# Attention outputs laid out by token, turned on TensorE instead of moved by DMA; third grams ahead of the MLP

## The diff under test

The output matmuls swap operands, so that an output tile is token-major: 128 tokens at the partitions, 48 features of a head in the row, even heads in one PSUM bank and odd heads in another. ScalarE and VectorE copy one bank each into `Y`. `turn_x` transposes `Y` on TensorE (3 transposes of 128x128 for each tile, 12 in a group), and ScalarE and VectorE write the high and low part to `mlpT` from there. The row DMAs and their waits are gone. Units (tile, head) are numbered by token tile first. The grams of group 2 and what reads them go from the MLP's later half in group 0 to its start; the order of VectorE's inverse steps, of `keys` and of TensorE's attention steps moves with them.

```diff
     def unit(n, par, a):
-        return HP * par + NP * n + a
+        t, b = divmod(n, NI // TT)
+        return HP * t + NP * (NI // TT * par + b) + a
...
-                    act.activation(yT2[0:R, B * t:B * t + B, 0, :, chunk(c)], y_at(k)[0:R], ACT.Copy).then_inc(e_yh, 1)
+                def outputs(g, t):
+                    act.wait_ge(yy[2 * t], 2 * (g + 1))
+                    act.wait_ge(yy[2 * t + 1], 2 * (g + 1))
...
+                    act.activation(y_rows(t, 0), y_at(0), ACT.Copy).then_inc(a_y, 1)
+                def x_high(g, n):
+                    act.wait_ge(x_turned, TT * g + n // B + 1)
+                    act.activation(mlpT[:, n, 0].rearrange("p c m -> p (c m)"), x_at(n), ACT.Copy).then_inc(e_xh, 1)
...
+                def outputs(g, t):                      # VectorE, the other parity
...
+                    dve.tensor_copy(y_rows(t, 1), y_at(1)).then_inc(d_y, 1)
+                def x_low(g, n):
+                    dve.wait_ge(e_xh, NI * g + n + 1)
+                    dve.tensor_tensor(mlpT[:, n, 1]..., x_at(n), mlpT[:, n, 0]..., ALU.subtract).then_inc(e_xl, 1)
                 def attention(g):                       # VectorE
                     if ahead:
                         scales(g + 1)
                         lower(g + 1)
+                        fold_steps(3)
                     keys(g, 0, 1)
                     if g == 0:
                         w_in_low()
                     if ahead:
-                        fold_steps(3)
-                    keys(g, 1, 1)
-                    if ahead:
                         fold_steps(2)
                         fold_steps(1)
                         rows_of_t(1)
-                    y_low(g, 0)
+                    keys(g, 1, 1)
                     if ahead:
                         rows_of_t(2)
-                    y_low(g, 1)
+                        rows_of_t(3)
+                    outputs(g, 0)
                     if ahead:
-                        rows_of_t(3)
-                    y_low(g, 2)
-                    y_low(g, 3)
+                        rows_of_t(4)
+                    x_low(g, 0)
+                    x_low(g, 1)
+                    outputs(g, 1)
...
+                    if g + 2 < GROUPS:                  # VectorE, before mlp_max(g, 0)
+                        systems(g + 2)
+                        cross_block(g + 2)
...
+                def turn_x(g, t):                       # TensorE
+                    pe.wait_ge(a_y, TT * g + t + 1)
+                    pe.wait_ge(d_y, TT * g + t + 1)
+                    for n in range(B * t, B * t + B):
+                        for c in range(KD):
+                            last = pe.transpose(x_at(n)[:, c * P:(c + 1) * P], Y[:, n, c * P:(c + 1) * P], ident[:])
+                    last.then_inc(x_turned, 1)
                 def attention(g):                       # TensorE
...
+                    solve_values(g, 2)
+                    solve_values(g, 3)
+                    if g:
+                        pe.wait_ge(seeded, g)
+                    grow(g, 0)
                     pe.wait_ge(a_xk, TT * g + 1)
                     pe.wait_ge(d_xk, TT * g + 1)
                     solve_keys(g, 1)
...
                     take_state(g, 1)
                     pe.wait_ge(a_xk, TT * g + 2)
+                    pe.wait_ge(d_xk, TT * g + 2)
                     if g:
                         output_state(g, 0)
+                    output_state(g, 1)
                     grow(g, 1)
                     pe.wait_ge(masked, 2 * (g + 1))
                     output_inner(g, 0)
                     take_state(g, 2)
+                    output_inner(g, 1)
                     grow(g, 2)
+                    turn_x(g, 0)
+                    output_state(g, 2)
+                    output_inner(g, 2)
                     take_state(g, 3)
+                    output_state(g, 3)
                     grow(g, 3)
                     output_inner(g, 3)
+                    if g + 2 < GROUPS:
+                        grams(g + 2)
 
                 def mlp_up(g, n):
-                    pe.wait_ge(ld_x[t], 16 * PIECES * (g + 1))
+                    pe.wait_ge(e_xl, NI * g + (B if n < B else NI))
                     if n == 3:
                         pe.wait_ge(p_mul, NI * g + 1)
-                    elif n == 2:
-                        pe.wait_ge(e_yl, NC * g + NC)
-                    else:
+                    elif n == 1 and g + 2 < GROUPS:
+                        pe.wait_ge(e_gx, g + 3)
+                        pe.wait_ge(d_gx, 1)
...
                 def mlp(g):
                     mlp_up(g, 0)
+                    turn_x(g, 1)
                     mlp_up(g, 1)
```

More of the change, by code:

```diff
@@ L94, in build @@
         ld_kv = sem("ld_kv"); ld_bet = [sem(f"ld_bet{i}") for i in range(2)]
-        ld_x = [sem(f"ld_x{i}") for i in range(TT)]
         stored = [sem(f"stored{i}") for i in range(2)]
@@ L105, in build @@
         hmm, ltr, x2mm, half_done = sems("hmm ltr x2mm half_done")
-        dve_step, root_done, low_ready, t_ready, td_ready, v_scaled, e_as, e_pt, z_tt, d_tt, d_xk, e_yl = sems("dve_step root_done low_ready t_ready td_ready v_scaled e_as e_pt z_tt d_tt d_xk e_yl")
-        e_gx, e_tb, e_m1, e_tt, a_xk, e_yh, a_od = sems("e_gx e_tb e_m1 e_tt a_xk e_yh a_od")
+        dve_step, root_done, low_ready, t_ready, td_ready, v_scaled, e_as, e_pt, z_tt, d_tt, d_xk, d_y, e_xl, d_od = sems("dve_step root_done low_ready t_ready td_ready v_scaled e_as e_pt z_tt d_tt d_xk d_y e_xl d_od")
+        e_gx, e_tb, e_m1, e_tt, a_xk, a_y, e_xh, a_od, x_turned, d_gx = sems("e_gx e_tb e_m1 e_tt a_xk a_y e_xh a_od x_turned d_gx")
         a_u = [sem(f"a_u{b}") for b in range(B)]; a_s = [sem(f"a_s{b}") for b in range(B)]
@@ L149, in build @@
         St = s1("St", [P, NC + 1, B, NP, D])
-        yT2 = s1("yT2", [P, NI, 2, NP, P], F32R)
+        WY = s1("WY", [P, KD * FF])
         mlpT = s1("mlpT", [P, NI, 2, KD, P], F32R)
@@ L166, in build, with scores_at @@
         w_out_t_sb = XE[:, 0:KD * FF].rearrange("p (c f) -> p c f", c=KD)
-        w_in_raw = yT2[:].rearrange("p n s a m -> p (n s a m)")[:, 0:KD * FF].bitcast(F32).rearrange("p (c f) -> p c f", c=KD)
+        w_in_raw = WY[:].rearrange("p (c f) -> p c f", c=KD)
+        Y = WY[:, 0:NI * DM].rearrange("p (n m) -> p n m", m=DM)
         bank = PS[:, :, :]
         def grams_at(g):
-            first = 4 if g == 1 else 0
+            first = (0, 4, 2)[g]
             return PS[:, first:first + 4, :].rearrange("p k (u j) -> p (k u) j", j=CH)
-        def scores_at(g, par):
-            first = (0 if g else 4) + 2 * par
-            return PS[:, first:first + 2, :].rearrange("p k (u j) -> p (k u) j", j=CH)
+        def scores_at(g):
+            first = 0 if g else 4
+            return PS[:, first:first + 4, :].rearrange("p k (u j) -> p (k u) j", j=CH)
         blocks_at = PS[:, 0:2, :].rearrange("p k (u j) -> p (k u) j", j=BL)
@@ L194, in xk_at, with y_at, y_rows, x_at @@
             return PS[:, 6 + c, :].rearrange("p (b a m) -> p b a m", b=B, m=CH)
-        def y_at(k):
-            return PS[:, 6 + k % 2, :].rearrange("p (b a m) -> p b a m", b=B, m=CH)
+        def y_at(par):
+            return PS[:, 6 + par, 0:B * NP * D].rearrange("p (b a d) -> p b a d", b=B, d=D)
+        def y_rows(t, par):
+            return Y[:, B * t:B * t + B].rearrange("p b (a k d) -> p b k a d", k=2, d=D)[:, :, par]
+        def x_at(n):
+            return PS[:, n if n < B else 4 + n, 0:DM]
         def slot(g, k):
@@ L208, in hb @@
             return PS[:, h_bank(n):h_bank(n) + 2, :].rearrange("p k n -> p (k n)")
[L210 to L230, removed]
         def first_kt(queue, par):
@@ L250, in load_kv @@
                     sp.dma_start(KP[:, :, V0:S0], kv[g]).then_inc(ld_kv, 16)
[L252 to L259, removed]
                 def store_rows(g):
@@ L283, in _ @@
                 for g in range(GROUPS):
-                    move_x(g, 0, row_pieces()[0:PIECES // 2])
-                    move_x(g, 1, row_pieces())
                     if g + 1 < GROUPS:
@@ L348, in odd_blocks @@
                     act.wait_ge(kk, 4 * (g + 1))
-                    for c in range(1 if g == 0 else 2):
+                    for c in range(2 if g == 1 else 1):
                         b = block(2 * c + 1)
@@ L363, in cross_blocks @@
                     act.wait_ge(e_as, g + 1)
-                    for c in range(2):
+                    for c in range(1 if g == 2 else 2):
                         a = block(2 * c)
@@ L388, in take_scores @@
                     act.wait_ge(qk, 4 * (g + 1))
-                    for par in range(2):
-                        last = act.activation(PT[:, HP * par:HP * par + HP], scores_at(g, par), ACT.Copy)
+                    for t in range(TT):
+                        last = act.activation(PT[:, HP * t:HP * t + HP], scores_at(g)[:, HP * t:HP * t + HP], ACT.Copy)
                     last.then_inc(e_pt, 1)
[L393 to L399, removed]
```

(97 more changed lines are left out.)

30 lines of the change are left out of this document (2 added, 28 removed).

## What the kernel has to compute

```python
def _attn_ref(q, k, v, beta):                       # [2, 8, 768, 48]
    k_n = k / (np.linalg.norm(k, axis=-1, keepdims=True) + 1e-06)
    for t in range(S):
        y[:, :, t] = np.einsum('bhd,bhde->bhe', q[:, :, t], state)
        v_old = np.einsum('bhde,bhd->bhe', state, kt)
        state = state + bt[:, :, :, None] * np.einsum('bhd,bhe->bhde', kt, vt - v_old)

def _moe_ref(x, w_in, w_out, g_ln):                 # x [1536, 384], w_in [384, 1024]
    h = x @ w_in
    e = np.exp(h - h.max(-1, keepdims=True))
    solu = h * e / (e.sum(-1, keepdims=True) + 1e-09)
    ln = (solu - mean) / np.sqrt(var + 1e-06) * g_ln
    return ln @ w_out

def _moe2_ref(x, w_gate, w1, w2, capacity):         # 8 experts, [384, 1024] and [1024, 384] each
    expert_idx = np.argmax(x @ w_gate, axis=1)
    ...
    h = np.maximum(np.einsum('ecd,edf->ecf', disp, w1), 0.0)
    y = np.einsum('ecf,efd->ecd', h, w2)
    ...
```

## The kernel as it stood

| what | value |
|---|---|
| TensorE busy | 380.6 us, 83% of the span |
| VectorE busy | 286.8 us, 63% |
| ScalarE busy | 231.7 us, 51% |
| granted TensorE clock in 79.8 to 91.2 us (slice 8 of 40) | 0.7 |
| granted TensorE clock in 125 to 148 us (slices 12, 13) | 0.8 |
| granted TensorE clock in 228 to 239 us (slice 21) | 0.8 |
| 8 transposes of 128x128 on TensorE, `mlp_turn`, at 95.19 us | 1.04 us |
| L1002, `mlp_up`, 216 matmuls of 512 columns | median 393 ns, longest 796 ns |

### One profiled run, no edit

How to read it: one execution, slowest core, us unless ns; L and a number is a source line. 1 busy time by engine, 2 the same in 40 slices (tenths; PEclk the granted TensorE clock), 3 DMA queues, 4 the chain that set the end, 5 groups by cost and what they waited for, 6 DMA issues and landing times. The chain is left out here.

```text
span 455.9 us, 13058 instructions
## 1 busy us (share of the span) xinstructions
PE 380.6 (83%) x5503; PEld 360.4 (79%) x5504; DVE 286.8 (63%) x529; ACT 231.7 (51%) x429; POOL 67.6 (15%) x76
## 2 busy tenths in 40 slices
PE   3286784999869979999879982499999998999991
PEld 3286783789768868998858981499999998999991
DVE  5999788388627668862115528676956956556650
ACT  3338363166822426743406642276876865556650
POOL 3101100000010000010000002622342343301102
PEclk9999999799988999999989996589999999999997
DMA  7994004890000267010150019718457557170000
GB/s 150 338 253 100 3 4 85 170 301 19 19 20 22 46 140 165 20 38 20 29 116 1 17 43 348 265 26 298 150 197 289 167 199 282 61 280 33 20 7 25
DMA packets 27876, 54.34 MB, mean 119 GB/s; under 512 B 4468, under 2 KB 21424, under 8 KB 27344
## 3 DMA queue, kind: packets, MB, share of 16 engines
q1 hardware_dynamic: 23648, 48.04, 34.9%
q0 software_dynamic: 3136, 4.73, 3.3%
q10 hardware_dynamic: 1040, 0.79, 0.7%
HBM read 44.30 MB, written 9.44 MB: 118 GB/s over the span
## 5 line engine op out<-in xcount | busy, mean ns | idle before, releaser
L1401 PE MATMUL PS<-xTh,w1h 128*128 128x224 f32 (+1 forms) x192 | 55.3, 288 | 4.1 <-DVE xTl L1309 1.8
L1002 PE MATMUL PS<-w_in_h,mlpT 128*128 128x512 f32 x144 | 49.6, 421 | 10.5 <-DMA mlpT<-yT 5.7
L1402 PE MATMUL PS<-xTl,w1h 128*128 128x224 f32 (+1 forms) x192 | 55.0, 286 | 0.0
L1403 PE MATMUL PS<-xTh,w1l 128*128 128x224 f32 (+1 forms) x192 | 55.0, 286 | 0.0
L1401 PE MATMUL PS<-w2h,hTh 128*128 128x384 f32 x136 | 46.1, 339 | 0.0
L1403 PE MATMUL PS<-w2h,hTl 128*128 128x384 f32 x136 | 45.5, 334 | 0.0
L1402 PE MATMUL PS<-w2l,hTh 128*128 128x384 f32 x136 | 45.5, 334 | 0.0
L1002 PEld LDWEIGHTS PS<-w_in_h,mlpT 128*128 128x128 f32 x144 | 29.1, 202 | 17.6 <-DMA mlpT<-yT 6.0
L1401 PEld LDWEIGHTS PS<-xTh,w1h 128*128 128x128 f32 x192 | 37.6, 196 | 5.1 <-issue 2.1
L1315 DVE SCALAR_TENSOR_TENSOR hTl<-PS,hTh 128x384 fp32r<-128x384 f32 x64 | 35.3, 552 | 7.9 <-ACT hTh L1175 7.9
L1344 POOL DMA_INDIRECT out<-yo,oiu x24 | 24.0, 1001 | 98.5 <-ACT yo L1186 86.1
(11 more groups left out here) (179 smaller groups left out, 867.1 us busy)
## 6 DMA issues: line engine op xcount, KB each, us to landing
w1r<-w SPq DMA_DIRECT2D x8, 1536.0 KB, 6.5
w2r<-w SPq DMA_DIRECT2D x8, 1536.0 KB, 10.9
KP<-kv SPq DMA_DIRECT2D x3, 1536.0 KB, 12.2
mlpT<-yT SPq DMA_DIRECT2D x12, 288.0 KB, 4.0
QT<-qt SPq DMA_DIRECT2D x6, 384.0 KB, 6.7
out<-zero SPq DMA_DIRECT2D x12, 192.0 KB, 3.6
x<-rowst SPq DMA_DIRECT2D x12, 192.0 KB, 1.9
XE<-w_out_t SPq DMA_DIRECT2D x1, 1536.0 KB, 6.7
```

The costliest lines, as they stand in the source:

```text
L1002: last = pe.matmul(PS[:, h_bank(n) + s, :], mlpT[:, n, x, c, :], w[:, c, o], start=(c == 0 and j == 0), stop=(c == KD - 1 and j == 2))
L1401: pe.matmul(out_ap, lhs[0], rhs[0], start=first, stop=False)
L1402: pe.matmul(out_ap, lhs[0], rhs[1], start=False, stop=False)
L1403: return pe.matmul(out_ap, lhs[1], rhs[0], start=False, stop=final)
```

## Timing with the edit

The kernel now needs 3.0% less time.

The changed kernel takes 445.39 us, median of 4 runs (443.64 to 447.61), against 458.25 us of the kernel before on the same chip: a ratio of 0.9697, with a 95% interval from 0.9599 to 0.9794. It is faster by about 13 us. The profiled execution took 443.64 us, its span is 441.6 us.

What follows compares the result with a forecast made beforehand. TensorE was taken to bound the first stage. Group 0 gains about 7 us, groups 1 and 2 about 5, together 12 to 13: 446.5 us, between 441 and 453.

Steps and rivals of the forecast that it cites:

- the 2.1 us of grams: Group 0: grams moved ahead fill what was the DMA wait, taking 2.1 us out of the MLP.
- the 3.7 us of waits for `lnTh`: Group 0's MLP: TensorE's waits for `lnTh`, behind VectorE's reading of the grams, go; 3.7 us gained.
- The first MLP matmul was to stay near 80 us: Group 0: attention ends some 3 us later, grams fill the former DMA wait, so the MLP starts near 80 us.
- its way to a slower kernel: Late key block idles TensorE, lowering the attention's clock; group 0 loses 8 us, others gain nothing: about 467 us; slower 0.04.
- The transposes: 12 added per group on TensorE; eight take 1.04 us, so 36 cost about 4.5 us.
- Group 0 as a whole: Attention and MLP of group 0: 2.5 + 2.1 + 3.7 less 0.8 for transposes, about 7 us gained.
- Groups 1 and 2: Both groups together: 5.7 us of DMA waits plus 2 of clock, less 3, about 5 us gained.
- The clock after the DMA waits: Starts of groups 0 and 2: lowered clock loses about 3.4 and 2.3 us, of which 4.5 counted as gain.

## Looking back

### Why the prediction was right

The prediction forecast 446.5 us, faster by about 12.5 us; measured are 445.39 us against 458.25. The direction, the range and the whole held. The path inside group 0 was another than forecast, with two errors that cancel: that the sum came out so near is in part luck.

**The main cause.** Most of the gain comes from the early place of the grams of group 2, and from the order of TensorE's work that goes with it, not from the DMAs that went. With the row path changed and the grams left late the kernel takes 453.71 us; with the grams early and the row DMAs kept, 448.94 us; with both, 445.39 us; before, 458 to 460 us. In the profiled executions the early grams are worth 9 to 10 us (spans of 455.9 to 446.6 us, and 451.4 to 441.6 us), the row path (outputs by token, their transposes and the new order of the attention, which no run takes apart) about 5. The place of the grams' gain is the MLP of group 0: 56.33 us before, 45.00 us with early grams alone.

**How the grams do it.** In the kernel before the late grams and the next group's scores lie in the same PSUM banks, and the scores wait for ScalarE's copy of the grams, so TensorE makes the scores near the very end, and after them it has little independent work to lay between two steps that wait for ScalarE. With the grams early, the scores go ahead of the third tile's product, and the fourth tile's two products go one between and one behind the two block products. With the grams and all that reads them early, but the last steps in the old order, the MLP of group 0 takes 53.13 us and not 45.15, and the kernel 452.83 us. So the order is most of what was won: 4.5 us of waits (0.9 of them not in the kernel before) and 3.5 us of work at a lower clock, most of it behind the longest wait, come with it. The clock's part is the less certain: with the late grams put back into the changed kernel (453.71 us) the same wait left the clock at 1.00 to the MLP's end, and it averaged 0.87 in the next attention instead. That late grams force the old order is read from the code; no run has late grams with the new order.

The prediction credited this place with the 2.1 us of grams and with the 3.7 us of waits for `lnTh` (the rows that ScalarE writes for the second product), said to stand behind VectorE's reading of the grams. That step was right only in that the waits went. The longer of the two, 2.09 us, returned unchanged with the old order and no gram copy near it. The shorter, 1.58 us, came back only with late grams, but behind ScalarE: in the kernel before ScalarE works without a pause from its second gram copies at 116.28 us to the end of this `lnTh` at 122.00 us, 2.05 us of it these copies and 1.54 us a table load and the gram roots. The prediction counted 3.7 us of idle time there; 5.6 us went.

**The first MLP matmul was to stay near 80 us.** It came at 83.54 us: this step failed. With VectorE's second key block (its part of the solved keys, which the state update needs) put behind three of its inverse steps, the state update was to start near 67.3 us and the attention to end some 3 us later, its other waits being shorter, with the grams in what was the DMA wait. TensorE stood for the key block for 5.58 us, up to 67.05 us, and the update's matmuls came from 68.38 us on, behind output matmuls. The attention's last output matmul came at 80.88 us, where before the attention had ended at 75.2 us: over 5.5 us later and not 3. Part is the clock, which the prediction had only in its way to a slower kernel: after the wait it averaged 0.67 from 67.0 to 74.6 us, where the kernel before has 0.98 over this whole attention. With VectorE's key block first and its copy of the outputs ahead of the later inverse steps the kernel takes 438.57 us, and this attention 27.00 us instead of 33.77. So this new wait, with its clock, gives back close to 7 us of what the change could bring.

**The transposes** were priced at 4.5 us for 36, from eight in 1.04 us (which makes 4.7). After the change six take 0.85 us in the attention and 0.82 us in the MLP of group 0, an estimate of 5 us for all: this term held.

**Group 0 as a whole** was forecast at 7 us gained and measured at 6.8 (attention and MLP: 85.74 us before, 78.92 after): the MLP gained 11.2, not about 7.5, and the attention lost 4.4, not about nothing. In the MLP the clock was worth more than the 2.5 us counted, an estimate of 4.3 us: TensorE's busy time there fell by 5.55 us, of which 2.1 are grams, and six transposes came in.

**Groups 1 and 2** were forecast at 5 us together and measured at 6.9 (138.4 us before for both attentions and MLPs, the last one up to the first routing matmul at 274.71 us; 131.4 us after, up to 260.12 us). The DMA waits of 2.5 and 3.1 us went as forecast, and with the row path alone they go too: the attention of group 2 takes 22.75 us then, 22.63 after the whole change, 25.50 before and 25.38 with the early grams alone. What was left out is that other idle time shrank too: of attention 1 TensorE idled 4.45 us before, 2.54 of them for the DMAs, and 0.94 us after, at a granted clock of 1.00 instead of 0.93.

**The clock after the DMA waits** was counted as 4.5 us. After the change the granted clock is 1.00 in the MLPs, where it had averaged 0.86 over the first 20.0 us of group 0's and 0.92 over the first 19.2 us of group 2's, so some 2.8 and 1.5 us by these numbers. That this comes of the DMA waits alone is not shown. With TensorE kept busy through these waits by matmuls of no use, the granted clock was 1.00 in the first 20 us of group 0's MLP, and yet this MLP took 57.04 us against 56.33, because the clock averaged 0.77 from 118 to 127.62 us and 0.50 from there to its end, around and behind the two waits for `lnTh` (1.00 and 0.78 before); the kernel took 455.84 us, with a ratio of 0.9895 whose interval reaches up to 1.0. What a stretch at the lower clock costs is read well from the rows; that the kernel gains it when one wait goes is open.

The Trainium skill (TensorE: Matmul & The Clock Gate, "HAM oscillation — how this bites in real kernels") says that a wait for data between two bursts of matmuls can leave the next burst cold. Here the trace agrees where VectorE's key block alone was put first: after waits of 4.76 and 3.17 us the granted clock was 0.53 and 0.50, so nearly or wholly 1.2 GHz, for 14.0 and 11.4 us. The same page ("Architectural detail: the array is 16× 32×32, not 1× 128×128") says that VectorE takes its instructions strictly in order; the trace of that same kernel agrees, as VectorE's inverse steps of group 1 stood 3.94 us behind a key block whose matmuls TensorE had not yet done.

### What to carry to other kernels

When a change moves a block of work, look at which buffers it held and what order of work stood around it on the engine that bounds: here the order that the early grams allow was worth more (4.5 us of waits and 3.5 us of clock) than the DMAs that the change was written around. A wait taken off TensorE is only won if the next link of the same VectorE queue is not just as late: moving VectorE's key block alone cost 10 us (445.39 to 455.73), moving it with the output copy behind it won 7 (438.57). Read the granted clock of each stretch beside each wait, and don't book it as a gain until the whole stage shows it.

### What was not expected of the hardware

The clock can stay down for much longer than the wait that precedes it. In the kernel with the key block alone put first, after 4.76 us of waiting TensorE worked 14.0 us at a mean granted clock of 0.53 with almost no idle time (13.95 us busy), and after 3.17 us it worked 11.4 us at 0.50. In the changed kernel a wait of 5.58 us was followed by 7.6 us at 0.67 and then by 1.00. In those 14.0 us a run of 26 output matmuls of 64x48 takes 1.63 us, and in the kernel with the output copy moved too, where that wait is 0.23 us, 26 of them take 0.94 to 0.96 us. Nor does the same wait always have the same clock behind it: after the 2.09 us wait for `lnTh` at the end of group 0's MLP the clock averaged 0.50 to the MLP's end with the early grams in the old order and with the DMA waits filled, 0.78 in the kernel before, and 1.00 in the changed kernel with late grams. What decides how far the clock falls and how long it stays down is open.
